# Attention before two gated layers: v read in longer runs, and the first division of block 0 moved ahead

**Profile.** The page is one execution under the profiler, slowest core; times in us unless marked ns, Lnnn a source line. Parts: engine busy times, 40 slices in busy tenths (PEclk is TensorE's granted clock), DMA queues, the critical chain, the costliest instruction groups (busy, mean ns, idle before and its releaser), DMA issues.

```text
span 947.1 us, 21207 instructions
## 1 busy us (share of the span) xinstructions
PE 935.0 (99%) x9008; PEld 916.1 (97%) x9008; DVE 682.7 (72%) x945; ACT 510.2 (54%) x681; POOL 180.6 (19%) x207
## 2 busy tenths in 40 slices
PE   7899999999999999999999999999999999999998
PEld 4899999999999999999999999999999999999998
DVE  4677667676767789889989889757446347678871
ACT  2788797888879894344343345434224224344541
POOL 0011212111121212001000003921000001657610
PEclk9999999999999999999999999999999999999999
DMA  8984457464564443444454342331130201335532
GB/s 251 305 260 136 146 186 229 146 213 152 191 206 130 138 172 118 152 132 159 124 192 150 115 134 95 128 124 56 52 115 34 100 35 56 123 101 189 186 117 78
DMA packets 65310, 135.59 MB, mean 143 GB/s; under 512 B 5568, under 2 KB 27584, under 8 KB 65216
## 3 DMA queue, kind: packets, MB, share of 16 engines
q1 hardware_dynamic: 54848, 98.58, 32.8%
q0 software_dynamic: 10368, 35.66, 10.5%
HBM read 87.03 MB, written 47.19 MB: 142 GB/s over the span
## 4 chain that ended last, share of the span: by engine, by line
PE 88%; DVE 7%; ACT 2%; issue 1%; DMA 1%; SPq 0%; POOL 0%; DVEq 0%; POOLq 0%; ACTq 0%
PE ps L640 27%; PE ps L642 27%; PE ps L641 27%; DVE units L1247 3%; PE ps L683 3%; PE ps L654 2%; PE ps L666 1%; ACT units L948 1%; PE ps L733 1%; DVE units L1272 1%; DMA early_v<-v_in 1%; DVE work L1233 1%; DVE work L1231 0%; DVE units L1227 0%; PE ps L703 0%
## 5 line engine op out<-in xcount | busy, mean ns | idle before, releaser
L640 PE MATMUL ps<-units 128*128 128x384 f32 (+1 forms) x1936 | 603.4, 312 | 0.7 <-DVE units L1272 0.3
L642 PE MATMUL ps<-units 128*128 128x384 f32 (+1 forms) x1936 | 599.8, 310 | 0.0
L641 PE MATMUL ps<-units 128*128 128x384 f32 (+1 forms) x1936 | 599.6, 310 | 0.0
L640 PEld LDWEIGHTS ps<-units 128*128 128x128 f32 x1936 | 367.3, 190 | 3.1 <-DVE units L1247 0.8
L641 PEld LDWEIGHTS ps<-units 128*128 128x128 f32 x1936 | 367.4, 190 | 0.0
L642 PEld LDWEIGHTS ps<-units 128*128 128x128 f32 x1936 | 367.3, 190 | 0.0
L948 ACT CAST units<-work 128x1024 fp32r<-128x1024 f32 x96 | 85.8, 939 | 119.7 <-DVE work L1233 112.5
L1098 ACT COPY work<-ps 128x384 f32<-128x384 f32 (+1 forms) x144 | 63.5, 454 | 148.7 <-PE ps L642 147.6
L1247 DVE TENSOR_TENSOR units<-work,units 128x1024 fp32r<-128x1024 f32 x96 | 101.5, 1099 | 8.7 <-ACT units L948 8.7
L537 POOL DMA_DIRECT2D g_dram<-work x64 | 46.7, 729 | 296.7 <-DVE work L1210 296.7
L1205 DVE SCALAR_TENSOR_TENSOR work<-work 128x768 f32<-128x768 f32 x64 | 61.1, 955 | 40.2 <-ACT work L923 40.0
(11 more groups left out here) (92 smaller groups left out, 770.9 us busy)
## 6 DMA issues: line engine op xcount, KB each, us to landing
g_dram<-work POOLq DMA_DIRECT2D x64, 384.0 KB, 3.6
work<-g_dram SPq DMA_DIRECT2D x48, 512.0 KB, 3.8
work<-qk_in SPq DMA_DIRECT2D x18, 768.0 KB, 6.4
work<-w_in POOLq DMA_DIRECT2D x40, 256.0 KB, 3.3
h_dram<-work SPq DMA_DIRECT2D x24, 384.0 KB, 2.9
work<-h_dram SPq DMA_DIRECT2D x18, 512.0 KB, 4.3
work<-y_dram SPq DMA_DIRECT2D x8, 768.0 KB, 6.5
out<-work SPq DMA_DIRECT2D x22, 256.0 KB, 2.3
```

What stands on the lines that cost most here:

```text
L640: pe.matmul(o, wh, mh, start=start, stop=False, skip_group_check=onto)
L641: pe.matmul(o, wh, ml, start=False, stop=False, skip_group_check=onto)
L642: return pe.matmul(o, wl, mh, start=False, stop=stop, skip_group_check=onto)
```

**Old kernel.**

- median of three runs: 952.18 us (950.83 to 952.58)
- the profiled execution: 948.87 us, its span 947.1 us
- TensorE matmul busy: 935.0 us, 99% of the span
- VectorE busy: 682.7 us, 72%
- ScalarE busy: 510.2 us, 54%
- DMA, mean: 143 GB/s, 65310 packets

**Task.**

```
# attention: B=4, H=8, S=768, D=64; chunks of 32 queries; keys = 8 memory + 16 left + 32 + 8 right = 64
for c in range(24):
    scores = (q_c @ k_full.T) / 8
    scores = scores - max(scores)          # over the 64 keys
    a = exp(scores);  a = a / (sum(a) + 1e-9)
    out[chunk c] = a @ v_full
x = out as 3072 tokens x 512
h = x @ w_in            # 512 -> 2048
g = h * cos(h)
y = g @ w_out           # 2048 -> 512
h2 = max(y @ w1, y @ w2, y @ w3)           # 512 -> 768
result = h2 @ w_out2    # 768 -> 512, all f32
```

**Patch.** The pieces of v, [head pair, parity, row half], are placed otherwise: the rows of the tile are sided by halves of the heads (heads 0 to 3 and 4 to 7) and no longer by odd and even pairs, so that each partition reads 512 elements in a row instead of 256. The score matmuls write to a place that fits this order, and the names of the axes follow in the shift, the values and the split of x. In block 0, VectorE takes the sums and the division of the first two subtiles behind the turn at tile 3; they were at tile 5, where the third subtile's stay. For the other blocks both stay at tile 5.

```diff
@@ -222,8 +222,8 @@
             return qk_at(n)[head_rows(r), a, at:at + KEYS]
 
         def values_in(n, a, r, c):
-            at = KC * (2 * (a // 2) + r) + D * c
-            return vals_at(n)[head_rows(a % 2), at:at + D]
+            at = KC * (2 * r + a % 2) + D * c
+            return vals_at(n)[head_rows(a // 2), at:at + D]
 
         def scores(n):
             if n < NSUB:
@@ -237,16 +237,16 @@
 
         def weighted(n):
             banks = ps[:, (4, 0, 2)[n]:(6, 2, 4)[n], :] if n < NSUB else ps[:, 4:6, :]
-            return banks.rearrange("p b (h s t) -> p b h s t", h=2, s=2)[:, :, :, 1 if n % NSUB == 1 else 0, :]
+            return banks.rearrange("p o (e s t) -> p o e s t", e=2, s=2)[:, :, :, 1 if n % NSUB == 1 else 0, :]
 
         def weighted_pair():
-            return ps[:, 4:6, :].rearrange("p b (h t) -> p b h t", h=2)
+            return ps[:, 4:6, :].rearrange("p o (e t) -> p o e t", e=2)
 
         def x_cols(t, part, j):
-            return x_at(t)[:, part, :, SUB * j:SUB * j + SUB].rearrange("p (h b) t -> p b h t", b=2)
+            return x_at(t)[:, part, :, SUB * j:SUB * j + SUB].rearrange("p (o e) t -> p o e t", o=2)
 
         def x_pair(t, part):
-            return x_at(t)[:, part, :, 0:2 * SUB].rearrange("p (h b) t -> p b h t", b=2)
+            return x_at(t)[:, part, :, 0:2 * SUB].rearrange("p (o e) t -> p o e t", o=2)
 
         def exps_before(n):
             t, j = divmod(n, NSUB)
@@ -354,9 +354,9 @@
                     sp.wait_ge(pv_done, 2 * NSUB + 1)
                 elif NSUB <= n < 3 * NSUB:
                     sp.wait_ge(pv_done, n - 2)
-                for odd in range(2):
-                    sp.dma_start(vals_at(n)[head_rows(odd), :].rearrange("p (b r x) -> p b r x", b=2, r=2),
-                                 v_in[n, :, :].rearrange("(r p) (b o x) -> o p b r x", r=2, b=2, o=2)[odd, :, :, :, :])\
+                for half in range(2):
+                    sp.dma_start(vals_at(n)[head_rows(half), :].rearrange("p (r x) -> p r x", r=2),
+                                 v_in[n, :, :].rearrange("(r p) (o x) -> o p r x", r=2, o=2)[half, :, :, :])\
                       .then_inc(v_sem(n)[0], 16)
 
             def load_wi(f):
@@ -651,7 +651,7 @@
                     for c in range(NCH):
                         chunk = slice(CH * c, CH * c + CH)
                         for r in range(2):
-                            mm = pe.matmul(scores(n)[chunk, a, r, :], queries_in(n, a, r, c), keys_in(n, a, r, c),
+                            mm = pe.matmul(scores(n)[chunk, 2 * (a % 2) + a // 2, r, :], queries_in(n, a, r, c), keys_in(n, a, r, c),
                                            start=True, stop=True)
                 mm.then_inc(qk_done, 1)
 
@@ -661,9 +661,8 @@
                     pe.wait_ge(pt_copied, n - 1)
                 elif n >= NSUB:
                     pe.wait_ge(pt_copied, n - n % NSUB)
-                for b in range(2):
-                    for r in range(2):
-                        mm = pe.transpose(turned(n)[:, 2 * b + r, :], prob[:, n % NSUB, 2 * b + r, :], ident[:, :])
+                for q in range(PAIRS):
+                    mm = pe.transpose(turned(n)[:, q, :], prob[:, n % NSUB, q, :], ident[:, :])
                 mm.then_inc(pt_done, 1)
 
             def values(n):
@@ -675,14 +674,14 @@
                         pe.wait_ge(x_ready, steps(n - 1))
                 pe.wait_ge(pt_copied, n + 1)
                 pe.sem_inc(tiles_open, 1)
-                for b in range(2):
+                for e in range(2):
                     for c in range(NCH):
                         chunk = slice(CH * c, CH * c + CH)
-                        for odd in range(2):
+                        for half in range(2):
                             for r in range(2):
-                                mm = pe.matmul(weighted(n)[head_rows(r), odd, b, chunk],
-                                               values_in(n, 2 * b + odd, r, c), prob_t(n)[head_rows(odd), 2 * b + r, chunk],
-                                               start=True, stop=True)
+                                mm = pe.matmul(weighted(n)[head_rows(r), half, e, chunk],
+                                               values_in(n, 2 * half + e, r, c),
+                                               prob_t(n)[head_rows(half), 2 * r + e, chunk], start=True, stop=True)
                 mm.then_inc(pv_done, 1)
 
             def hidden(t, f):
@@ -1163,10 +1162,9 @@
                 dve.wait_ge(max_done, n + 1)
                 if t:
                     dve.wait_ge(pt_done, n - NSUB + 1)
-                dve.tensor_tensor(prob[:, j, :, :].rearrange("p (b r) (o k) -> p r b o k", b=2, o=2),
-                                  sc.rearrange("p (b o) r k -> p r b o k", o=2),
-                                  smax[:, j, :, :].rearrange("p r (b o) -> p r b o", o=2).unsqueeze(4)
-                                  .broadcast_to([P, 2, 2, 2, KEYS]), ALU.subtract).then_inc(shifted, 1)
+                dve.tensor_tensor(prob[:, j, :, :].rearrange("p (r e) (o k) -> p r (e o) k", r=2, o=2),
+                                  sc.rearrange("p a r k -> p r a k"),
+                                  smax[:, j, :, :].unsqueeze(3).broadcast_to([P, 2, PAIRS, KEYS]), ALU.subtract).then_inc(shifted, 1)
 
             def sums(j0, j1, count, exps):
 
@@ -1308,8 +1306,9 @@
                         elif f == 3:
                             shift(n + 2)
                         elif f == 5:
-                            sums(0, 2, steps(n), exps_before(n))
-                            normalise(0, 2, steps(n))
+                            if t:
+                                sums(0, 2, steps(n), exps_before(n))
+                                normalise(0, 2, steps(n))
                             sums(2, 3, steps(n + 2), exps_before(n + 2))
                             normalise(2, 3, steps(n + 2))
                         elif f == 9 and t == 0:
@@ -1317,7 +1316,10 @@
                     if f % 2:
                         i = FPAIRS * t + f // 2
                         turn(i)
-                        if f == 13 and not last:
+                        if f == 3 and t == 0:
+                            sums(0, 2, steps(n), exps_before(n))
+                            normalise(0, 2, steps(n))
+                        elif f == 13 and not last:
                             x_low(n + 2)
                         if i:
                             gated(i - 1)
```

**Outcome.** Change in run time: -0.55%.

The changed kernel took 946.61 us, median of five runs (945.27 to 948.24), against 952.24 us (950.83 to 954.67) for the kernel before. The ratio is 0.9945, with a 95% interval of 0.9926 to 0.9964. The forecast was 949.7 us, 947.6 to 951.9: the direction holds, the gain is about twice the one forecast.

The account below looks back on a forecast made before the run. TensorE, busy 99% of the span, was taken to set the time. From 952.2 us, 2.0 for the division wait and 0.6 for the v loads gave 949.6; predicted 949.7 us, 947.6 to 951.9 for eight times in ten.

Parts of the forecast that it names:

- The early division takes 2.0 us of waiting away: At TensorE's turn of block 0's first two probability tiles, 46.2 us: probabilities ready 3 us before asked, 2.0 us wait gone.
- Long runs of v give 0.6 us: First three v loads: TensorE waits 0.53 and 0.78 us for them; half of that 1.3 us counted, 0.6 us.
- The unnamed stalls can absorb the gain or grow: The 2.14 us TensorE stall at 20.49 us, clock 0.62 behind it, could absorb the v-load part or grow.
- the second term: The 0.6 us taken off the sum for TensorE's shorter waits for the first v loads.
- The sum: Whole-kernel reckoning from the time before: 952.2 - 2.0 - 0.6 = 949.6 us.
- Against it: Strongest counter-case: new load order moves unnamed stalls; a second 2.1 us stall plus low clock costs about 3.5 us, 953.1 us.
- Little idle time follows that could take the gain back: On TensorE after the earlier turn and gating: little idle time to undo the gain; no size given.

**Why the prediction was right in its direction and wrong in its size.**

The forecast was 949.7 us, 2.5 us under the kernel before, with 947.6 to 951.9 as its range; measured were 946.61 against 952.24 us, 5.6 us. Repeated with more executions the means are 948.57 against 952.64 us, 4.1 us (2.7 to 5.3 from the spread of the executions). **The main cause is less idle time of TensorE in the first 60 us, 8.5 us in the trace of before and 6.5 and 6.0 us in two traces of the changed kernel, and with it less time at the lower clock.** The early division alone made the kernel 2.3 us faster in the mean (949.71 us median against 953.38), the longer runs of v alone 1.4 us (951.0 us). Of the 4.1 us, 1.3 us is what the low clock took less, reckoned as (1 - mean granted clock) x span of each execution (4.68 us in the mean before, 3.39 us after), and 2.8 us is the rest. The 1.3 us is part of the two shares and does not come on top of them: the same reckoning gives 1.2 us less for the early division alone and 0.7 us less for the long runs alone. That each part acts is shown by these run times and not by the total idle time in single traces: with one part alone it is 8.3 us in either trace, hardly under the 8.5 us of before, whose unnamed stalls were the shortest of all kernels with the old runs.

- *The early division takes 2.0 us of waiting away, by filling VectorE's idle 2.88 us.* Right. In the trace of after sum and division run from 38.58 to 41.55 us, 2.6 us before TensorE wants them, and the gating follows at once. The wait fell from 2.0 us to nothing. The part is worth 2.3 us alone and 2.7 us on top of the long runs. (TensorE had finished eight hidden tiles by then, 0 to 7, and not seven; nothing hangs on it.)
- *Long runs of v give 0.6 us, half of the 1.3 us that TensorE waited for the first v loads.* This step failed in its mechanism. The waits for v in the changed kernel are 1.2 us, and 0.9 us in the mean of five traces with 1 KB runs and of three with 2 KB alike. What came out shorter are two stalls without a releaser in the profile, near 20 and 35 us: 3.4 us together in the trace of before, 2.1 us in that of after, and 4.9 against 2.6 us in the means of the same five and three traces (3.2 us if two more such stalls that only the second group has are counted). By the run times the part is worth 1.4 us alone and 1.7 us on top of the early division; averaged, 1.6 us, with 0.5 to 2.6 us as the interval. So it is shown to act, and likely by more than 0.6 us, but 0.6 us is not excluded. With the 1 KB runs put back in the changed kernel, and its new order kept, the mean rose by 1.9 us (-0.1 to 3.9): that it is the run length and not the order rests on this one comparison.
- *The unnamed stalls can absorb the gain or grow.* They were seen and named, but only as a danger. In the traces with 2 KB runs they are shorter, which is the likely source of the second term; no run ties them to the time by themselves.
- *The sum started from the median, its terms came from one trace, and the low clock had no term.* This is the second step that failed. The profiled execution of before took 948.87 us, 3.4 us less than the median. In the 35 executions on one chip the granted clock told two kinds apart: 950.08 us at 0.996 and above, 954.35 us at 0.995 and below, and 21 were of the second kind. The trace showed the first. The changed kernel had 1 of 12 of the second. The sum put this at nothing; it gave 1.3 us of the gain.
- *That the wait for the division is one of those that bring the clock down* is shown in a kernel that had it longer: 3.0 us of idle time, then half clock from 55 to about 58 us, and 956.61 us. For the wait of 2.0 us itself it is only supported: with dummy matmuls in it no execution of 12 had a mean clock of 0.995 or less, 6 of 17 did without them, but the time did not move measurably (ratio 0.9983 to 1.0008). In the trace of before the clock stayed at 1.00 behind this wait.
- *Against it: the new order moves the stalls and a low stretch, 953.1 us.* It did not happen. The price of 3.5 us was also too low by the rows it stood on: a stall of 2.1 us and the low stretch behind it, (1 - 0.62) x 9 = 3.4 us, make 5.5 us.
- *Little idle time follows that could take the gain back.* Not so in the trace of after: an unnamed stall of 1.0 us at 58 us and a wait of 1.0 us near 395 us are places where its lead over the trace of before fell, from 4.0 us at the transposes to 2.3 us at the end.

Against executions of its own kind the forecast was near: at a clock of 0.996 and more the kernels differ by 1.8 us in the median, the two profiled executions by 2.3 us, and the means with the clock loss left out by 2.8 us, where the sum had 2.6. That the first five runs gave 5.6 us is in part luck: the changed kernel was on its better side there, 946.61 us against 948.34 us in the repetition, whose interval (0.9945 to 0.998, 1.9 to 5.2 us) holds the 2.5 us of the forecast.

What stays open: what the unnamed stalls are. They come while the DMA engines are full (shares of 0.81 to 1.12 in the stretches between 12 and 46 us of the traces before and after) and are shorter with fewer packets, which would fit something of TensorE's own that is fetched beside the loads (the profile has an instruction queue of 71 packets). That is a guess; no run isolated it. They also differ from trace to trace with no edit ahead of them: 3.4 us in the kernel before, 6.4 us in the kernel whose division comes later, behind both stalls. The shares of the two parts have intervals of about 1.7 us each way, so that they are of one size is all that can be said of them.

**What to carry to other kernels.**

Before a wait is priced from a trace, compare the profiled execution's own time and clock with the median: if it lies 3 us under it, the trace shows the good case, and the usual one has a cost that no row names. An idle stretch of TensorE costs its length and sometimes a stretch of half clock after it (here 3.0 us, and 1.7 us for the clock), so a term for the clock belongs in the sum, by how often its executions show it. Where a load is lengthened in its runs while the DMA engines are full, look beyond the wait for this load: here that wait stayed, and what gain there was came out elsewhere.

**What the runs showed of the hardware that was not expected.**

- The mean granted clock of whole executions of one kernel on one chip ran from 0.991 to 0.998, and their times from 956.42 to 948.42 us with it.
- The same half clock showed up in or behind idle stretches of different length: 2.1 us (18.35 to 20.49 us in the kernel before, the clock falling within it), 2.8 and 3.0 us (the kernel with the later division); and a wait of 2.7 us, in the kernel with the long runs alone, had no low clock behind it in its trace. The length alone did not decide. Its stretch behind that wait:

```profile
46.00:60.00 14.00, 13.00 (x194) 12.71 (x195) 10.42 (x15) 11.63 (x18) 2.07 (x3) 1.00 1.03 340
```

- 6144 packets fewer, of 65310, at the same bytes, moved the time of a kernel whose TensorE is busy for 99% by 1.6 us, averaged over two comparisons (0.5 to 2.6), though TensorE waited no less for the loads with the longer runs.
